# A top-32 threshold from the larger and smaller keys of pairs, with a new order of the engines

**Trace summary.** How to read it: one execution, slowest core, us unless ns; L and a number is a source line. 1 busy time by engine, 2 the same in 40 slices (tenths; PEclk the granted TensorE clock), 3 DMA queues, 4 the chain that set the end, 5 groups by cost and what they waited for, 6 DMA issues and landing times.

```text
span 754.7 us, 14092 instructions
## 1 busy us (share of the span) xinstructions
PE 714.8 (95%) x4952; PEld 560.2 (74%) x4952; DVE 699.2 (93%) x1512; ACT 583.9 (77%) x975; POOL 541.1 (72%) x698
## 2 busy tenths in 40 slices
PE   5687999999999999999999999999999999999998
PEld 2254778777878778787878787877787878787886
DVE  6999999999999999999999999999999999999400
ACT  4898877878878878787878787878787878787831
POOL 2777677868686868777776767686768686868743
PEclk9889999999999999999999999999999999999999
DMA  8531000031220000101110000012122000000000
GB/s 272 176 120 50 8 8 22 8 119 43 91 79 22 9 22 8 53 20 41 54 43 7 22 8 9 22 39 88 43 91 79 19 11 19 12 15 1 15 15 14
DMA packets 23397, 33.93 MB, mean 45 GB/s; under 512 B 2592, under 2 KB 11808, under 8 KB 23328
## 3 DMA queue, kind: packets, MB, share of 16 engines
q1 hardware_dynamic: 23328, 33.04, 13.9%
HBM read 28.31 MB, written 4.72 MB: 44 GB/s over the span
## 4 chain that ended last, share of the span: by engine, by line
PE 64%; POOL 18%; DVE 6%; issue 5%; ACT 4%; DMA 2%; SPq 0%; POOLq 0%; ACTq 0%
PE ps_u L461 17%; PE ps_y L503 10%; PE ps_u L466 8%; PE ps_s L411 7%; PE ps_s L392 6%; PE ps_y L507 5%; PE ps_o L439 5%; POOL p_sb L839 4%; PE ps_u L492 4%; POOL p_sb L854 4%; DVE p_sb L772 3%; POOL xT_lo L807 3%; POOL g_lo L822 3%; DVE top L779 2%; ACT x_sb L578 1%
## 5 line engine op out<-in xcount | busy, mean ns | idle before, releaser
L779 DVE MAX8 top<-p_sb 128x8 f32<-128x576 f32 x432 | 303.1, 741 | 0.0
L839 POOL TENSOR_TENSOR p_sb<-x_sb,p_sb 128x576 f32<-128x576 f32 x144 | 202.6, 1430 | 30.6 <-ACT p_sb L587 30.2
L772 DVE MATCH_REPLACE8 p_sb<-top,p_sb 128x576 f32<-128x576 f32 x288 | 211.0, 738 | 0.0
L854 POOL TENSOR_SCALAR p_sb<-p_sb,recip 128x576 f32<-128x576 f32 x144 | 106.6, 752 | 43.7 <-DVE recip L742 43.3
L503 PE MATMUL ps_y<-w_hi,g_hi 128*128 128x512 f32 x288 | 119.4, 415 | 0.0
L461 PE MATMUL ps_u<-win_hi,xT_hi 128*128 128x512 f32 x288 | 117.5, 408 | 0.3 <-ACT raw L650 0.3
L610 ACT ACTIVATE pT<-ps_s 128x512 f32<-128x512 f32 (+1 forms) x144 | 85.7, 650 | 41.5 <-PE ps_s L411 41.5
L578 ACT ACTIVATE x_sb<-ps_s 128x576 f32<-128x576 f32 x144 | 87.4, 645 | 37.5 <-PE ps_s L392 32.8
L503 PE MATMUL ps_y<-w_lo,g_hi 128*128 128x512 f32 x288 | 113.0, 392 | 0.0
L461 PE MATMUL ps_u<-win_lo,xT_hi 128*128 128x512 f32 x288 | 112.7, 391 | 0.0
L596 ACT ACTIVATE p_sb<-p_sb,neg_max 128x576 f32<-128x576 f32 x144 | 110.6, 769 | 0.4
(11 more groups left out here) (57 smaller groups left out, 987.2 us busy)
## 6 DMA issues: line engine op xcount, KB each, us to landing
v_sb<-v_in SPq DMA_DIRECT2D x32, 320.0 KB, 4.1
k_sb<-k_in SPq DMA_DIRECT2D x16, 288.0 KB, 3.6
q_sb<-q_in SPq DMA_DIRECT2D x69, 64.0 KB, 1.8
y_out<-y_sb SPq DMA_DIRECT2D x16, 256.0 KB, 2.0
g_tok<-w_in SPq DMA_DIRECT2D x5, 512.0 KB, 3.4
raw<-w_out SPq DMA_DIRECT2D x10, 256.0 KB, 3.4
pT<-w_in SPq DMA_DIRECT2D x3, 512.0 KB, 5.1
y_sb<-w_out SPq DMA_DIRECT2D x6, 256.0 KB, 2.6
```

The lines of the kernel that those rows point to most:

```text
L772: dve.match_replace(out=left[:, t, :], in_to_replace=best[:, t, EIGHT * r:EIGHT * r + EIGHT], in_values=x[t] if r == 0 else left[:, t, :], ...
L779: dve.max(best[:, t, EIGHT * r + EIGHT:EIGHT * r + 2 * EIGHT], left[:, t, :]).then_inc(found, 1)
L839: pool.tensor_tensor(p, x_sb[:, s % XS, t, :], p, ALU.subtract).then_inc(arg_ready, 1)
L854: pool.tensor_scalar(p, p, recip[:, s % TS, t:t + 1], 1.0, ALU.mult, ALU.mult).then_inc(p_ready, 1)
```

**Old kernel.**

| | before |
|---|---|
| median of 3 runs | 759.39 us |
| profiled execution, first to last instruction (span) | 754.7 us |
| TensorE matmul busy | 714.8 us (95%) |
| VectorE busy | 699.2 us (93%) |
| ScalarE busy | 583.9 us (77%) |
| GpSimd busy | 541.1 us (72%) |
| chain that ended last, by engine | PE 64%, POOL 18%, DVE 6% |

**Computes.**

```python
def _attn_ref(q, k, v):                      # (4, 8, 576, 64) each
    scores = scale * np.matmul(q, k.transpose(0, 1, 3, 2))
    kth = np.partition(scores, -32, axis=-1)[..., -32:-31]
    scores = np.where(scores >= kth, scores, -1000000000.0)
    scores = scores - np.max(scores, axis=-1, keepdims=True)
    attn = np.exp(scores)
    attn = attn / (np.sum(attn, axis=-1, keepdims=True) + 1e-09)
    return np.matmul(attn, v)

def _moe_ref(x, w_in, w_out):                # x (2304, 512), w_in (512, 2048), w_out (2048, 512)
    h = x @ w_in
    sp = np.where(h > 20.0, h, np.log1p(np.exp(np.minimum(h, 20.0))))
    return (h * np.tanh(sp)) @ w_out
```

**Modification.** For each duo, VectorE first makes the larger and the smaller key of each pair (key i with key i + 288) with two `tensor_tensor` instructions over both tiles (`larger`, `smaller`), written to `p_sb`. The 32 largest of the larger keys and the 16 largest of the smaller keys are found with `max` and `match_replace` on 288 keys each. `meet` takes the minimum of the smaller list with a reversed part of the larger list, and `threshold` takes the largest of the result and the last of the larger list: the 32nd largest of all. `larger` and `smaller` of the next duo stand around `meet`. GpSimd's `negate` reads the limit from `kth`. The lists of all engines are in a new order, and the loads of the sync engine too. The core of the diff (TensorE's and GpSimd's new lists are cut after their first entries, ScalarE's and the sync engine's are left out):

```diff
@@ -7,6 +7,7 @@
 F32R = mybir.dt.float32r
 ALU = mybir.AluOpType
 ACT = mybir.ActivationFunctionType
+AX = mybir.AxisListType
 
 P = 128
 B, H, S, D = 4, 8, 576, 64
@@ -36,8 +37,23 @@
 XS, PS_, TS, LISTS = 3, 3, 4, 2
 
 
-INVERSE_AT = (30, 26, 32, 32)
-PER = 14
+INVERSE_AT = (49, 49, 48, 47)
+PER = 22
+
+
+REST = TOPK // 2
+STEPS = 24
+LAST = B * H * S // (2 * P) - 1
+
+
+def step_at(s, n):
+
+    if n < 2:
+        return n + 1 if s == 0 else STEPS * s - 1 + 2 * n
+    if s == LAST:
+        return STEPS * s + 1 + n
+    return STEPS * s + (n + 1 if n < 22 else 2 * n - 20)
+
 
 BLOW_UP = 2.0 ** 90
...
         p_sb = sb("p_sb", [P, PS_, 2, S])
-        top = sb("top", [P, LISTS, 2, TOPK])
+        top = sb("top", [P, LISTS, 2, TOPK + REST])
         limit = sb("limit", [P, TS, 2])
         neg_max = sb("neg_max", [P, TS, 2])
+        kth = sb("kth", [P, TS, 2])
...
+            def next_q(s):
+                if s >= FIRST_Q:
+                    load_q(s)
+
...
             def store(m):
+                if not in_blocks(m):
+                    return
                 sp.wait_ge(y_copied, m + 1)
...
-
+                transposes(4 * m + 2)
+                down(m - 1, 0)
+                turn(m - 1, 2)
+                low_w(12 * m + 11)
+                low_w(12 * m + 12)
+                scores(4 * m + 6)
+                low_w(12 * m + 13)
...
 
+            def larger(s):
+                if not in_duos(s):
+                    return
+                if s >= PS_:
+
+                    dve.wait_ge(pT_ready, 2 * (s - PS_) + 2)
+                dve.wait_ge(x_copied, 2 * s + 2)
+                x = x_sb[:, s % XS, :, :]
+                dve.tensor_tensor(p_sb[:, s % PS_, :, 0:HALF], x[:, :, 0:HALF], x[:, :, HALF:S],
+                                  ALU.max).then_inc(found, 1)
+
+            def smaller(s):
+                if not in_duos(s):
+                    return
+                x = x_sb[:, s % XS, :, :]
+                dve.tensor_tensor(p_sb[:, s % PS_, :, HALF:S], x[:, :, 0:HALF], x[:, :, HALF:S],
+                                  ALU.min).then_inc(found, 1)
+
+            def best(s, t, half, r, n, after):
+
+                inverse_ahead_of(s, n)
+                at = TOPK * half + EIGHT * r
+                dve.wait_ge(found, step_at(s, after))
+                dve.max(top[:, s % LISTS, t, at:at + EIGHT],
+                        p_sb[:, s % PS_, t, HALF * half:HALF * half + HALF]).then_inc(found, 1)
+
+            def strike(s, t, half, r, n, after):
+
+                inverse_ahead_of(s, n)
+                at = TOPK * half + EIGHT * r
+                left = p_sb[:, s % PS_, t, HALF * half:HALF * half + HALF]
+                dve.wait_ge(found, step_at(s, after))
+                dve.match_replace(out=left, in_to_replace=top[:, s % LISTS, t, at:at + EIGHT],
+                                  in_values=left, imm_value=NEG).then_inc(found, 1)
+
+            def meet(s):
+
+                lists = top[:, s % LISTS, :, :]
+                dve.wait_ge(found, step_at(s, 21))
+                dve.tensor_tensor(lists[:, :, TOPK:TOPK + REST], lists[:, :, TOPK:TOPK + REST],
+                                  lists[:, :, TOPK - 2:TOPK - 2 - REST:-1], ALU.min).then_inc(found, 1)
+
+            def threshold(s):
+
+                dve.wait_ge(found, step_at(s, 22))
+                dve.tensor_reduce(kth[:, s % TS, :], top[:, s % LISTS, :, TOPK - 1:TOPK + REST], AX.X,
+                                  ALU.max).then_inc(found, 1)
+
             def topk(s):
-                x = [x_sb[:, s % XS, t, :] for t in range(2)]
-                best = top[:, s % LISTS, :, :]
-
-                left = p_sb[:, s % PS_, :, :]
                 if s >= LISTS:
 
                     dve.wait_ge(negmax_ready, s - LISTS + 1)
-                for t in range(2):
-                    inverse_ahead_of(s, t)
-                    dve.wait_ge(x_copied, 2 * s + t + 1)
-                    dve.max(best[:, t, 0:EIGHT], x[t]).then_inc(top8_ready, 1)
-                for r in range(TOPK // EIGHT - 1):
-                    for t in range(2):
-                        inverse_ahead_of(s, 2 + 4 * r + t)
-                        if r == 0 and t == 0 and s >= PS_:
-
-                            dve.wait_ge(pT_ready, 2 * (s - PS_) + 2)
-                        if r == 0:
-                            dve.wait_ge(top8_ready, 2 * s + t + 1)
-                        else:
-                            dve.wait_ge(found, 12 * s + 4 * r - 1 + t)
-                        dve.match_replace(out=left[:, t, :],
-                                          in_to_replace=best[:, t, EIGHT * r:EIGHT * r + EIGHT],
-                                          in_values=x[t] if r == 0 else left[:, t, :],
-                                          imm_value=NEG).then_inc(found, 1)
-                    for t in range(2):
-                        inverse_ahead_of(s, 4 + 4 * r + t)
-                        dve.wait_ge(found, 12 * s + 4 * r + 1 + t)
-                        dve.max(best[:, t, EIGHT * r + EIGHT:EIGHT * r + 2 * EIGHT],
-                                left[:, t, :]).then_inc(found, 1)
-
+                best(s, 0, 0, 0, 2, 0)
+                best(s, 1, 0, 0, 3, 0)
+                best(s, 0, 1, 0, 4, 1)
+                best(s, 1, 1, 0, 5, 1)
+                strike(s, 0, 0, 0, 6, 2)
+                strike(s, 1, 0, 0, 7, 3)
+                strike(s, 0, 1, 0, 8, 4)
+                strike(s, 1, 1, 0, 9, 5)
+                best(s, 0, 0, 1, 10, 6)
+                best(s, 1, 0, 1, 11, 7)
+                best(s, 0, 1, 1, 12, 8)
+                best(s, 1, 1, 1, 13, 9)
+                strike(s, 0, 0, 1, 14, 10)
+                strike(s, 1, 0, 1, 15, 11)
+                best(s, 0, 0, 2, 16, 14)
+                best(s, 1, 0, 2, 17, 15)
+                strike(s, 0, 0, 2, 18, 16)
+                strike(s, 1, 0, 2, 19, 17)
+                best(s, 0, 0, 3, 20, 18)
+                best(s, 1, 0, 3, 21, 19)
+                larger(s + 1)
+                meet(s)
+                smaller(s + 1)
+                threshold(s)
+
+            larger(0)
+            smaller(0)
             for s in range(DUOS):
                 topk(s)
             for s in range(DUOS, DUOS + 3):
-                for n in range(PER):
+                for n in range(2, PER):
                     inverse_ahead_of(s, n)
...
                 if not in_duos(s):
                     return
-                pool.wait_ge(found, 12 * s + 12)
-                pool.tensor_scalar(limit[:, s % TS, :], top[:, s % LISTS, :, TOPK - 1], BLOW_UP, None,
+                pool.wait_ge(found, step_at(s, 23))
+                pool.tensor_scalar(limit[:, s % TS, :], kth[:, s % TS, :], BLOW_UP, None,
                                    ALU.mult).then_inc(limit_ready, 1)
...
             for m in range(FIRST_ROUND, BLOCKS + 1):
+                guard(4 * m + 2)
+                negate(4 * m + 3)
+                normalise(4 * m + 2)
+                exponent(4 * m + 3, 0)
+                split_in(8 * m + 6)
+                split_g(m - 1, 1)
+                exponent(4 * m + 3, 1)
+                guard(4 * m + 3)
+                negate(4 * m + 4)
+                normalise(4 * m + 3)
...
-    nc = bacc.Bacc("TRN2", target_bir_lowering=False, num_devices=1)
+    nc = bacc.Bacc("TRN2", target_bir_lowering=False, num_devices=1, dynamic_dma_scratch_size=8192)
```

More of the change, by code:

```diff
@@ L54 @@
 FIRST_ROUND = -2
+FIRST_Q = 10
 NW = FF // 2
@@ L179, in program @@
         x_copied = sem("x_copied")
-        top8_ready = sem("top8_ready")
         found = sem("found")
@@ L344, in _ @@
             load_in(7)
-            for m in range(BLOCKS + 1):
-                next_v(4 * m + 2)
-                load_q(4 * m + 10)
-                next_k(4 * m + 7)
[L349 to L359, removed]
+            for m in range(FIRST_ROUND, BLOCKS + 1):
+                next_v(4 * m)
+                next_q(4 * m + 8)
+                next_v(4 * m + 1)
+                next_q(4 * m + 9)
+                next_k(4 * m + 5)
+                next_v(4 * m + 2)
+                next_v(4 * m + 3)
+                store(m - 1)
+                next_q(4 * m + 10)
+                next_k(4 * m + 8)
+                next_q(4 * m + 11)
+                next_k(4 * m + 6)
+                next_k(4 * m + 7)
             sp.wait_ge(y_stored, 16 * stores(BLOCKS - 1))
@@ L512, in _ @@
             for m in range(FIRST_ROUND, BLOCKS + 1):
+                transposes(4 * m + 2)
[5 more added lines that the diff above has]
+                low_w(12 * m + 13)
+                turn(m - 1, 3)
+                low_w(12 * m + 14)
+                down(m - 1, 1)
                 transposes(4 * m + 3)
@@ L517, in _ @@
                 low_w(12 * m + 15)
+                scores(4 * m + 7)
+                low_w(12 * m + 16)
                 values(4 * m + 3)
-                scores(4 * m + 7)
                 down(m - 1, 2)
-                low_w(12 * m + 16)
```

(130 more changed lines are left out.)

**Forecast.** VectorE sets the pace, TensorE 2% behind: VectorE's 0.35 us less per duo, 25 us over 72 duos, is capped by TensorE's 10.8 us of gaps, so the time falls by about 11 us to 748 us; range 739 to 788 us.

**Outcome.** The kernel now needs 1.7% more time.

The changed kernel takes 771.33 us (median of 4 runs, 771.01 to 772.31) against 759.08 us before (median of 4 runs measured with it): 1.0171 times as long, 95% interval 1.015 to 1.0192. The forecast was 748 us; the time went 12 us the other way.

What follows compares the result with a forecast made beforehand.

Steps and rivals of the forecast that it cites:

- VectorE's sum: VectorE's search for a duo: maxima, matches, two-input instructions and small steps add up to 9.3 us, 0.35 us less.
- TensorE as the limit that takes over: From 120 to 680 us TensorE's limit lies 2% from VectorE's and caps whatever VectorE gains.
- TensorE's unchanged work: TensorE's work from 120 to 680 us stays as it was and takes back most of VectorE's 25 us gain.
- only its gaps can close: TensorE can lose only its 10.8 us of idle time between 120 and 680 us, about 11 us off.
- the new order may open gaps: A caveat that the lists' new order may open gaps; no size was given.
- The rival: VectorE's new two-input instructions wait for GpSimd: 1.05 us per duo, about 805 us; weighed as partial, chance of slower 0.37.
- GpSimd's instructions of 1.43 us: GpSimd is busy 74% of the stretch, mostly in these; two waits per duo at half of one cost 1.05 us.

**Why the prediction was wrong.**

The prediction was 748 us: VectorE's step per duo would shrink from 9.65 to 9.3 us, and TensorE, two per cent behind with unchanged work, would lose its gaps and set the end. The kernel took 771.33 us against 759.08 us: inside the range of 739 to 788 us, but 12 us the other way.

*VectorE's sum: right.* A duo takes it 9.33 us where nothing holds it up. A maximum or a match over 288 keys costs about 0.36 us start to start, a two-input instruction over 576 elements 0.66 us.

*TensorE as the limit that takes over: right in kind.* The chain that ended last lies on TensorE for 85%, against 64% before.

*"TensorE's unchanged work", of which "only its gaps can close": this is the step that failed.* The matmuls are the same, their order is not, and the list that takes over as the limit is slower than the one it was read from. The main cause of the measured outcome is that new order: with the old search put back on VectorE and every other engine's list left new, the kernel still took 767.9 us against 758.9 us, 9.0 of the 12.3 us, with the same 39.4 us per block of four duos as with the new search, against 38.8 us before. Per block, the work grew by 0.38 us (`values` of two duos no longer stand together, 5.02 against 4.71 us; `transposes` cost 4.00 against 3.80 us; `turn` is 0.11 us shorter), and the gap did not close but changed its cause: 0.94 us per block of waiting for GpSimd's `normalise` went, 1.13 us came, since `scores` stands straight behind the `transposes` whose PSUM it writes over and awaits ScalarE's copy. Moving one `values` back beside the other, and nothing else, brought 771.3 to 764.4 us, with 0.33 us less per block. Moving `scores` away from the `transposes` brought only 3.7 us, as other waits stood close behind. The prediction did say that the new order may open gaps, but gave that no time; that `scores` follows `transposes` at once and that the `values` are split could be read in TensorE's new list, and the timelines before had prices: 2.34 us for two `values` together against 1.24 us for one alone in the first blocks, and 1.20 us for ScalarE's two copies of the transposed weights, which `scores` now awaits.

*The rival, VectorE's two-input instructions waiting for GpSimd, 805 us if it happened: rightly weighed as partial for this order, but its role was missed.* In the changed kernel a `larger` takes 1.70 instead of 0.74 us about once per block, and a `guard` of GpSimd (its two-column step on the sums) about 1.05 instead of 0.22 us. The first, with the subtraction of GpSimd beside which it stretches:

```profile
128.46 1.29 POOL L889 TENSOR_TENSOR g_lo<-raw,g_hi 128x512 fp32r<-128x512 f32 x1
128.67 1.70 DVE L778 TENSOR_TENSOR p_sb<-x_sb 128x576 f32<-128x576 f32 x1
```

That is about 1 us of VectorE's time per block, where the rival had priced 1.05 us per duo, and neither hold-up shows in the repeating blocks' time, which TensorE sets. The Trainium skill, "SBUF — State Buffer", section "Who interferes with whom", says that a VectorE instruction with two SBUF inputs contends with a GpSimd instruction that reads SBUF; the traces agree, with the 1.70 and 1.05 us above. With every other engine left in the old order, the new search took 793.7 to 803.8 us, depending on where one inverse stood, and there these instructions meet GpSimd's work: in the 803.8 us run a subtraction of GpSimd took 2.6 instead of 1.3 us, and in the 793.7 us run the two-input instructions cost VectorE 0.71 us more per duo. That 803.8 us lies beside the rival's 805 us is luck: in that run mostly GpSimd's instructions stretched and VectorE waited for the late sums. The rival's working was also loose: GpSimd's instructions of 1.43 us were 202.6 of its 541.1 us and not most of them, and 0.70 us more for each of 72 duos is 50 us, about 809 us. So the forecast's notion of a gain from the search with the order a side matter was upside down: the search needs an order that keeps the two engines apart better than the old one, and this order pays for that on TensorE.

*What stays open.* About 3 us of the loss are not in the order alone (771.3 us against 767.9 us with the old search put back). By the timelines they lie in the first blocks and the last, and no run isolates them. TensorE's granted clock may have a part in them: over the first 80 us it was 0.87 of full speed in the changed kernel, 0.89 with the old search and 0.91 before. From 25 to 30 us the changed kernel had 0.50, the lower of the two levels (1.2 of 2.4 GHz), and in the 5 us ahead of that TensorE was busy for 2.6 us. Nor was TensorE's old list tried alone with everything else new, so that the order's 9.0 us are laid to TensorE's list by its timelines and by the two single moves. Whether other orders keep the engines apart at a lower price on TensorE was not tried beyond these moves.

**What to carry to other kernels.**

When two engines are within a few per cent of each other, a faster step on one is worth only the other's gaps, and the other's list must be priced as it will be, not as it was: look in the new list for neighbours that share a buffer and for pairs that were split. Where an engine's list is reordered along with a change, put the old step back under the new order; one run tells the price of the order from the gain of the step. An instruction with two SBUF inputs on VectorE is best placed where GpSimd is idle: beside GpSimd's work `larger` took 1.70 instead of 0.74 us here.

**What the runs showed of the hardware that was not expected.**

The hold-up between VectorE and GpSimd can be several times as long as the instruction that waits. A GpSimd instruction of two columns (0.22 us) took up to 1.12 us, a VectorE instruction of 32 columns (0.18 us) up to 1.40 us. One row each of two source views (durations in ns, least, median and greatest; first and last start) shows it: of `guard` in the changed kernel, and of `meet` in the kernel before with the new search alone and one inverse moved to a later place:

```profile
L912 POOL TENSOR_SCALAR denom<-denom x72: 217/223/1120, 28.4 to 730.6; 128x2 f32<-128x2 f32 x72
```

```profile
L805 DVE TENSOR_TENSOR top<-top x72: 172/180/1397, 19.4 to 742.4; 128x32 f32<-128x32 f32 x72
```

TensorE's change of kind of work has its price too: after the change the first matmul of `up` behind `values` takes 0.33 us to the next start (325.33 to 325.66) and 0.23 us behind a `down` (310.61 to 310.84).
